# The last query block of two attention heads in one tile of 128 rows

## What was changed

For each pair, the 64 last queries of both heads are put under each other in one tile of 128 rows (`q_rest`, head 0 in columns 0 to 63 of rows 0 to 63, head 1 in columns 64 to 127 of rows 64 to 127, zeros elsewhere). The scores of this block are six matmuls on 128 rows in one piece, s4, instead of two pieces with six on 64 rows each; s5 is taken out of the tables, and the other entries stay in their slots. Bias, exponential and sum are one operation on 128 rows and 576 columns each in place of two on 64 rows; the weights of w4 are transposed in five operations instead of ten. The causal mask of the block is a product with a 0/1 tile and the addition of a tile of zeros and 1e9, instead of a select by index. q is transposed in five tiles of 128 rows instead of six of 96, split as 384 and 256 columns instead of 288 and 288. The inverse sums of the block are laid out by a copy of their own, and its outputs are scaled by an operation for each head. The loads of q and of the sums by key are four transfers per pair instead of two; the copy `cum_qp` on GpSimd falls away. The program is built with `dynamic_dma_scratch_size=1024`, which was not set before.

```diff
+            def load_q(pair):
+                for h in range(2):
+                    one = qh[pair * 2 + h, 0:AT[FULL], :].rearrange("(t x) d -> x t d", x=P)
+                    sp.dma_start(q_raw[:, :, h, :], one).then_inc(q_in, 16)
+                    sp.dma_start(q_rest[h * REST:(h + 1) * REST, h, :], qh[pair * 2 + h, AT[FULL]:S, :])\
+                        .then_inc(q_in, 16)
...
+                    one = cum_dram[pair * 2 + h:pair * 2 + h + 1, 0:AT[FULL]]
+                    sp.dma_start(cum_k[:, h, :], one.to_broadcast([P, AT[FULL]])).then_inc(cum_in, 16)
+                for h in range(2):
+                    one = cum_dram[pair * 2 + h:pair * 2 + h + 1, :]
+                    sp.dma_start(cum_k_rest[h * REST:(h + 1) * REST, :], one.to_broadcast([REST, S]))\
+                        .then_inc(cum_rest_in, 16)
...
+                if i == FULL:
+                    pool.wait_ge(cum_rest_in, (p + 1) * 32)
                 if p:
                     for name in (("w0",), ("w1",), ("w2a", "w2b"), ("w3a", "w3b"), ("w4a", "w4b"))[i]:
                         pool.wait_ge(t_filled[T_BANK[name]], T_NTH[p - 1, name])
+                if i == FULL:
+                    nc.gpsimd.tensor_scalar(z_rest[:], cum_k_rest[:], -1.0, cum_q_rest[:, p:p + 1], ALU.mult,
+                                            ALU.add).then_inc(bias_raw, 1)
+                    pool.wait_ge(bias_raw, p * NBLK + i + 1)
+                    diag = z_rest[:, AT[FULL]:S]
+                    nc.gpsimd.tensor_tensor(diag, diag, keep_rest[:], ALU.mult).then_inc(rest_kept, 1)
+                    pool.wait_ge(rest_kept, p + 1)
+                    nc.gpsimd.tensor_tensor(diag, diag, mask_rest[:], ALU.add).then_inc(bias_ready, 1)
+                    return
...
+                if part:
+                    done = nc.gpsimd.tensor_copy(inv_rep[:, 1, :, :].rearrange("p h d -> p (h d)"),
+                                                 z_inv[:, FULL, 0:1].to_broadcast([P, 2 * D]))
+                done.then_inc(inv_spread, 1)
...
+                    if piece == "q":
+                        for m, tile in enumerate(((0, 1, 2), (3, FULL))[t]):
+                            block = q_rest[:] if tile == FULL else q_raw[:, tile, :, :]
+                            done = nc.tensor.transpose(t_bank[t][:, m * P:(m + 1) * P],
+                                                       block.rearrange("p h d -> p (h d)"), ident[:])
+                        done.then_inc(t_filled[t], 1)
+                        continue
...
-                          "s3": [(3, 0, AT[4], 0)], "s4": [(4, 0, HALF, 0)], "s5": [(4, HALF, S, 0)]}[piece]
+                          "s3": [(3, 0, AT[4], 0)], "s4": []}[piece]
...
+                if piece == "s4":
+                    for m, (a, b) in enumerate(((0, 0), (1, 0), (0, 1))):
+                        for half in range(2):
+                            done = nc.tensor.matmul(s_bank[half][:, 0:HALF], q_t[:, a, AT[FULL]:Q_COLS],
+                                                    k_t[:, b, half * HALF:(half + 1) * HALF], start=m == 0, stop=m == 2)
+                            if m == 2:
+                                done.then_inc(s_filled[half], 1)
...
                 i, heads, first, end = HOLDS[name]
-                for h in heads:
-                    pe.wait_ge(exp_done[h], p * NBLK + i + 1)
+                for h in heads[:1] if i == FULL else heads:
+                    pe.wait_ge(exp_done[h], p * (NBLK - h) + i + 1)
                 bank_free(p, name)
                 pe.sem_inc(passed["pe"], 1)
-                r = SIZE[i]
+                r = P
+                if i == FULL:
+                    heads = (0,)
...
-                for h in range(2):
-                    act.wait_ge(s_read[h], p * S_PARTS + Z_DONE[i])
+                for h in range(1 if i == FULL else 2):
+                    act.wait_ge(s_read[1 if i == FULL else h], p * S_PARTS + Z_DONE[i])
                     w = z_view(h, i)
-                    nc.scalar.activation(w, w, ACT.Exp, bias=z_min[0:SIZE[i], h, i:i + 1], scale=-1.0,
-                                         accum_out=z_sum[0:SIZE[i], p % 2, i, h:h + 1]).then_inc(exp_done[h], 1)
+                    nc.scalar.activation(w, w, ACT.Exp, bias=z_min[:, h, i:i + 1], scale=-1.0,
+                                         accum_out=z_sum[:, p % 2, i, h:h + 1]).then_inc(exp_done[h], 1)
...
+            def add_bias_rest(p):
+
+                for half in range(2):
+                    dve.wait_ge(s_filled[half], (p + 1) * S_USES)
+                    dve.wait_ge(bias_ready, p * NBLK + NBLK)
+                    if half:
+                        dve.wait_ge(s_read[0], (p + 1) * S_PARTS)
+                    dve.sem_inc(passed["dve"], 1)
+                    cols = z_rest[:, half * HALF:(half + 1) * HALF]
+                    col = FULL if half else NBLK
+                    nc.vector.tensor_tensor_reduce(
+                        out=cols, in0=s_bank[half][:, 0:HALF], in1=cols, scale=1.0,
+                        scalar=z_min[:, 0, NBLK:NBLK + 1] if half else HUGE, op0=ALU.add, op1=ALU.min,
+                        accum_out=z_min[:, 0, col:col + 1]).then_inc(s_read[half], 1)
...
-                x = x_all[:, x_part(p, part)]
-                nc.vector.tensor_tensor(x, x, t_bank[bank][:, 0:PART_W[part]], ALU.mult).then_inc(t_free[bank], 1)
+                x, w = x_all[:, x_part(p, part)], min(PART_W[part], AT[FULL] - PART_AT[part])
+                done = nc.vector.tensor_tensor(x[:, 0:w], x[:, 0:w], t_bank[bank][:, 0:w], ALU.mult)
+                if part:
+                    for h in range(2):
+                        own = x_all[h * D:(h + 1) * D, x_part(p, part)][:, w:w + REST]
+                        inverse = t_bank[bank][h * D:(h + 1) * D, w + h * REST:w + (h + 1) * REST]
+                        done = nc.vector.tensor_tensor(own, own, inverse, ALU.mult)
+                done.then_inc(t_free[bank], 1)
...
-                    if piece == "s5":
-                        add_bias(p, 4, 5, 0, HALF, S, 6)
```

More of the change, by code:

```diff
@@ L32 @@
 SIZE = [AT[i + 1] - AT[i] for i in range(NBLK)]
-Z_AT = [sum(AT[1:i + 1]) for i in range(NBLK + 1)]
-Z_COLS = Z_AT[NBLK]
+FULL = NBLK - 1
+Z_AT = [sum(AT[1:i + 1]) for i in range(NBLK)]
+Z_COLS = Z_AT[FULL]
+Q_COLS = NBLK * P
 PARTS = [(0, 3), (3, NBLK)]
@@ L138 @@
 T_NTH, SPLIT_NTH, T_TOTAL = count_t_uses()
-S_USES, S_PARTS = 5, 6
-S_FREE = {"s1": 0, "s2": 2, "s3": 3, "s4": 4, "s5": 5}
-Z_DONE = [1, 2, 3, 4, 6]
+S_USES, S_PARTS = 4, 5
+S_FREE = {"s1": 0, "s2": 2, "s3": 3, "s4": 4}
+Z_DONE = [1, 2, 3, 4, 5]
 def reach(step, per_step, n):
@@ L291, in rwkv_mixer_kernel @@
         one_mu = sb("small", 0, "one_mu", [P, 2, CT])
-        cum_q = sb("small", 0, "cum_q", [P, NBLK, 2 * PAIRS])
-        cum_qp = sb("small", 0, "cum_qp", [P, NBLK, 2])
+        cum_q = sb("small", 0, "cum_q", [P, FULL, 2 * PAIRS])
+        cum_q_rest = sb("small", 0, "cum_q_rest", [P, PAIRS])
+        keep_rest = sb("small", 0, "keep_rest", [P, REST])
+        mask_rest = sb("small", 0, "mask_rest", [P, REST])
         z_min = sb("small", 0, "z_min", [P, 2, NBLK + 1])
@@ L296, in rwkv_mixer_kernel @@
         z_inv = sb("small", 0, "z_inv", [P, NBLK, 2])
-        q_raw = sb("att", 0, "q_raw", [TR, 6, 2, D])
+        q_raw = sb("att", 0, "q_raw", [P, FULL, 2, D])
+        q_rest = sb("att", 0, "q_rest", [P, 2, D])
         k_raw = sb("att", 0, "k_raw", [TR, 6, 2, D])
         v_raw = sb("att", 0, "v_raw", [P, NBLK, 2, D])
-        q_t = sb("att", 0, "q_t", [P, 2, S], F32R)
+        q_t = sb("att", 0, "q_t", [P, 2, Q_COLS], F32R)
         k_t = sb("att", 0, "k_t", [P, 2, S], F32R)
         v_hl = sb("att", 0, "v_hl", [P, NBLK, 2, 2, D], F32R)
-        cum_k = sb("att", 0, "cum_k", [P, 2, S])
+        cum_k = sb("att", 0, "cum_k", [P, 2, AT[FULL]])
+        cum_k_rest = sb("att", 0, "cum_k_rest", [P, S])
         z = sb("att", 0, "z", [P, 2, Z_COLS])
+        z_rest = sb("att", 0, "z_rest", [P, S])
         p_t = sb("att", 0, "p_t", [P, 2, 2, 3 * PART_W[0]], F32R)
@@ L358, in rwkv_mixer_kernel @@
         ident_ready, x_zero, sums_set = sem("ident_ready"), sem("x_zero"), sem("sums_set")
+        mask_made, mask_set, rest_set = sem("mask_made"), sem("mask_set"), sem("rest_set")
+        keep_spread, rest_kept = sem("keep_spread"), sem("rest_kept")
         s_loaded, s_relu, zero_set = sem("s_loaded"), sem("s_relu"), sem("zero_set")
@@ L362, in rwkv_mixer_kernel @@
         q_in, k_in, v_in, cum_in = sem("q_in"), sem("k_in"), sem("v_in"), sem("cum_in")
-        v_hi, v_split, qp_copied = sem("v_hi"), sem("v_split"), sem("qp_copied")
+        cum_rest_in = sem("cum_rest_in")
+        v_hi, v_split = sem("v_hi"), sem("v_split")
         bias_raw, bias_ready = sem("bias_raw"), sem("bias_ready")
@@ L389, in z_view @@
         def z_view(h, i):
-            return z[0:SIZE[i], h, Z_AT[i]:Z_AT[i + 1]]
+            return z_rest[:] if i == FULL else z[:, h, Z_AT[i]:Z_AT[i + 1]]
         def by_key(part, hl):
```

(68 more changed lines are left out.)

44 lines of the change are left out of this document (19 added, 25 removed).

## The computation

```python
# q, k, v: (4, 8, 576, 64), s: (4, 8, 576), all float32
scores = scale * np.matmul(q, k.transpose(0, 1, 3, 2))
cum    = np.cumsum(np.maximum(s, 0.0), axis=-1)
bias   = -(cum[:, :, :, None] - cum[:, :, None, :])
scores = np.where(causal, -1e9, scores + np.minimum(bias, 0.0))
scores = scores - np.max(scores, axis=-1, keepdims=True)
attn   = np.exp(scores)
attn   = attn / (np.sum(attn, axis=-1, keepdims=True) + 1e-9)
x = np.matmul(attn, v)             # then laid out as (4, 576, 512)
# x -> gated layer (w_k, w_v, w_r; widths 512 and 1024) -> mixer (w_tok1, w_tok2, w_ch1, w_ch2)
```

## Where the time went without the edit

| | before |
|---|---|
| median of three runs | 922.92 us |
| profiled execution, its span | 920.5 us |
| PE busy | 875.0 us (95%), 5797 matmuls and transposes |
| DVE busy | 515.2 us (56%) |
| ACT busy | 377.8 us (41%) |
| POOL busy | 396.7 us (43%) |
| share of the chain that ended last | PE 76%, issue 7%, POOL 7%, DVE 5%, ACT 4% |

### Its profile

The page is one execution under the profiler, slowest core; times in us unless marked ns, Lnnn a source line. Parts: engine busy times, 40 slices in busy tenths (PEclk is TensorE's granted clock), DMA queues, the critical chain, the costliest instruction groups (busy, mean ns, idle before and its releaser), DMA issues.

```text
span 920.5 us, 16464 instructions
## 1 busy us (share of the span) xinstructions
PE 875.0 (95%) x5797; PEld 769.7 (84%) x5797; DVE 515.2 (56%) x1193; ACT 377.8 (41%) x950; POOL 396.7 (43%) x684
## 2 busy tenths in 40 slices
PE   5876889999999999999999999999999999999998
PEld 4665678888899988998899997888888888888898
DVE  3667577878878788788766754124322422242232
ACT  2575576557565675656634442121111112111111
POOL 4575888766967769677755615400000000000000
PEclk9997799999999999999999999999999999999999
DMA  4661212141131320413013114100110020010010
GB/s 103 196 182 39 64 42 52 28 104 40 45 100 27 86 58 20 98 46 87 1 46 154 46 53 163 51 1 1 46 52 1 23 75 1 1 47 1 1 46 24
DMA packets 79968, 51.74 MB, mean 56 GB/s; under 512 B 60240, under 2 KB 69072, under 8 KB 79888
## 3 DMA queue, kind: packets, MB, share of 16 engines
q1 hardware_dynamic: 79888, 50.70, 19.0%
HBM read 41.17 MB, written 9.51 MB: 55 GB/s over the span
## 4 chain that ended last, share of the span: by engine, by line
PE 76%; issue 7%; POOL 7%; DVE 5%; ACT 4%; DMA 1%; SPq 1%; DVEq 0%; POOLq 0%; ACTq 0%
PE psum L174 57%; PE psum L782 6%; PE psum L738 4%; PE psum L753 3%; POOL sq L661 2%; ACT z L970 2%; POOL v_hl L584 1%; PE psum L719 1%; DVE p_t L1174 1%; DVE z L1156 1%; POOL z L598 1%; PE psum L763 1%; POOL k_lo L665 1%; PE psum L849 1%; PE psum L836 1%
## 5 line engine op out<-in xcount | busy, mean ns | idle before, releaser
L1314 DVE SCALAR_TENSOR_TENSOR hid_lo<-psum,hid_hi 128x512 fp32r<-128x512 f32 (+1 forms) x60 | 38.3, 638 | 154.5 <-ACT hid_hi L1081 154.5
L1081 ACT ACTIVATE hid_hi<-psum 128x512 fp32r<-128x512 f32 (+1 forms) x60 | 33.3, 555 | 201.5 <-PE psum L174 201.5
L598 POOL TENSOR_SCALAR z<-cum_k,cum_qp 128x128 f32<-128x128 f32 (+4 forms) x160 | 92.5, 587 | 47.5 <-DMA cum_k<-cum_scratch 34.7
L970 ACT ACTIVATE z<-z,z_min 128x128 f32<-128x128 f32 (+4 forms) x160 | 95.0, 596 | 36.2 <-DVE z_min L1156 36.0
L174 PE MATMUL psum<-u_hi,c_hi 128*128 128x512 f32 (+1 forms) x240 | 90.3, 376 | 0.0
L174 PE MATMUL psum<-hid_hi,c_hi 128*128 128x512 f32 (+1 forms) x240 | 90.0, 375 | 0.0
L174 PE MATMUL psum<-hid_hi,c_lo 128*128 128x512 f32 (+1 forms) x240 | 88.6, 369 | 0.0
L174 PE MATMUL psum<-u_hi,c_lo 128*128 128x512 f32 (+1 forms) x240 | 88.6, 369 | 0.0
L174 PE MATMUL psum<-hid_lo,c_hi 128*128 128x512 f32 (+1 forms) x240 | 88.6, 369 | 0.0
L174 PE MATMUL psum<-u_lo,c_hi 128*128 128x512 f32 (+1 forms) x240 | 88.6, 369 | 0.0
L1156 DVE CUSTOM_DVE_ANT_0 z<-psum,z 128x128 f32<-128x128 f32 (+4 forms) x160 | 70.5, 478 | 24.8 <-PE psum L738 18.1
(11 more groups left out here) (131 smaller groups left out, 2171.9 us busy)
## 6 DMA issues: line engine op xcount, KB each, us to landing
cum_k<-cum_scratch SPq DMA_DIRECT2D x32, 288.0 KB, 3.6
q_raw<-in_q SPq DMA_DIRECT2D x32, 144.0 KB, 2.6
k_raw<-in_k SPq DMA_DIRECT2D x32, 144.0 KB, 3.0
mixed_scratch<-gate SPq DMA_DIRECT2D x32, 144.0 KB, 1.8
x_t<-mixed_scratch SPq DMA_DIRECT2D x8, 576.0 KB, 4.6
out<-o_sb SPq DMA_DIRECT2D x18, 256.0 KB, 2.0
v_raw<-in_v SPq DMA_DIRECT2D x32, 128.0 KB, 2.3
c_raw<-in_moe_w_ch SPq DMA_DIRECT2D x4, 768.0 KB, 6.5
```

What stands on the lines that cost most here:

```text
L598: done = nc.gpsimd.tensor_scalar(z_view(h, i), cum_k[0:r, h, 0:n], -1.0, cum_qp[0:r, i, h:h + 1], ALU.mult, ALU.add)
L970: nc.scalar.activation(w, w, ACT.Exp, bias=z_min[0:SIZE[i], h, i:i + 1], scale=-1.0, accum_out=z_sum[0:SIZE[i], p % 2, i, h:h + 1]).then_i ...
L1081: nc.scalar.activation(hid[f % 3][0][:, 0, 0:WIDTH[j]], s_bank[f % 2][:, 0:WIDTH[j]], ACT.Relu)\
L1314: nc.vector.scalar_tensor_tensor(lo, s_bank[f % 2][:, 0:WIDTH[j]], 0.0, hi.bitcast(F32), ALU.max, ALU.subtract).then_inc(hid_lo, 1)
```

## Measured

About level: a run takes 0.46% more time than it did.

The changed kernel takes 927.14 us (median of 20 runs, 922.64 to 931.25), the kernel before 922.94 us (median of 20, 920.35 to 930.16). The ratio is 1.0046 with a 95% interval of 1.0029 to 1.0063: slower by about 4.2 us, where 918.7 us was forecast.

The account below looks back on a forecast made before the run. The prediction took PE to bound the turns and delays between engines to count too in the first pairs; 3.7 us from PE's work over 16 pairs plus 0.5 us in the start made 4.2 us, so 918.7 us, range 914.0 to 923.0.

Parts of the forecast that it names:

- a gain of 0.5 us: First four pairs: about 1 us from a shorter chain, half taken back by q's longer first half and new set-up.
- Only time taken from PE counts: Turns of two pairs and a gated step: PE busy 49.29 of 50 us, DVE 41.12, so PE sets the pace.
- 3.7 of the forecast 4.2 us: PE work over 16 pairs, 0.23 us less each: scores 0.29 less, weight transposes 0.07 less, q's transposes 0.13 more.
- the 0.46 of the forecast: PE work saved in a turn of two pairs, forecast as 0.23 us less per pair.
- The missing step s5 may shorten the chain by 0.3 us each: First four pairs, no engine full: other engines' savings and the missing s5 shorten each pair's chain, about 1 us.
- The way to the other side: Longer first half of q and more, smaller transfers delay q and k; PE waits 0.5 us more per pair, about 927 us.
- The other engines' savings: Mostly off the path: ACT drops a 0.77 us exponential, DVE two 0.50 us additions, POOL a 0.85 us bias, partly paid back.

## Afterwards

### Why the prediction was wrong

**The main cause.** The kernel works through 16 pairs of attention heads. Its start is the time up to the first product of the gated layer, in which the first four pairs run; after it come turns, each of two pairs and one step of the gated layer. For a pair, w1 to w4 are the attention weights of its blocks of queries, which TensorE transposes and VectorE then splits off in their low parts. The change made the kernel slower in its start, where TensorE waits for other engines and where the forecast had a gain of 0.5 us. Of the 4.2 us at most 0.9 is seen behind it: from the first gated product to the end the kernel before takes 792.2 us and the changed one 793.1 and 792.0. The first gated product itself comes at 128.3 us before, and at 135.2 and 132.7 us in two traces after. The largest piece is the fourth pair, 3.5 us, and in it one mix of x on VectorE (a step ahead of the gated layer: x times a coefficient, plus a second tile). It works on two tiles in SBUF and takes about 0.5 us alone; before the change it took 1.99 us, with GpSimd at work on tiles in SBUF at the same time, and after the change 6.61 and 6.60 us, while four GpSimd operations went by. The low part of the weights w1 stands behind it in VectorE's order, and TensorE's wait for the banks that it frees grew from 1.60 to 7.24 us. Shown by taking it away: with three mixes one slot later, behind those low parts, this wait was 0.71 us, the changed kernel took 914.05 us and the kernel before, with the same edit, 915.09 us. So with the mixes out of the way no cost of the change is seen. With the mixes in place and two of the gated weights' splits on ScalarE and GpSimd moved instead, the mix fell to 2.28 us and the wait to 1.76 us. That alone did not bring the time back (926.97 us, ratio to the kernel before 1.0015, 0.9993 to 1.0038): the long mix of the third pair stayed, and the clock was low again in the fourth. Shown is therefore that the 4.2 us are there only while the three mixes stand in their old place, and not that this one mix makes them up.

The waits do not add up to the time one by one. In the fourth pair TensorE was idle for 12.8 us after the change and for 5.1 before, yet the stretch grew by 3.5 us only, because the kernel before did its work there in 23.1 us, at a mean granted clock of 0.74, and the changed one in 19.0 us, at 0.82. Little of that is work saved by the change: between two earlier pairs, both at full clock, TensorE's work took 16.9 us before and 16.7 after.

The Trainium skill, "SBUF — State Buffer", section "Who interferes with whom", says that a VectorE instruction with two inputs in SBUF contends with a GpSimd instruction that reads SBUF, and, of VectorE's two-port modes, that whoever issues first gets the shared pair of ports for the whole instruction. The traces agree: of the fifteen single mixes that took 1.7 us and more in the first 130 us of the eight traces, thirteen end 0.31 to 0.34 us behind the end of a GpSimd operation. They show besides that the loser can be passed over by several operations in a row (four, 6.6 us). VectorE's low parts of w1, with one input in PSUM, followed at once and took 1.01 us in both kernels, with GpSimd at work beside them.

**"Only time taken from PE counts" in a turn, since TensorE is busy 99% there.** This step, on which 3.7 of the forecast 4.2 us rested, failed: time was taken from TensorE, and more than forecast, and a turn became longer. TensorE's work in a turn (the time between the starts of its pieces, less the idle time that the trace records) fell from 58.44 to 57.50 us, 0.94 us and not the 0.46 of the forecast: the five weight transposes cost 0.46 us and not 0.68, the six scores 0.86 and not 0.79, and q 0.49 where it had cost 0.47. (The forecast took 0.135 us for a transpose from the chain, 0.81 us for six; from start to start in the timeline of the kernel before the same six take 0.63 us.) But its waits rose from 0.71 to 2.12 us, and the turn from 59.15 to 59.62. The waits of a later turn, before (timeline of PE):

```profile
220.73 1.83 PE L782 MATMUL psum<-p_t,v_hl 128*128 128x384 f32 x12 [0.33 <-POOL v_hl L584]
228.56 0.52 PE L763 MATMUL psum<-ident,inv_rep 128*128 128x128 f32 x3 [0.21 <-DVE p_t L1174]
250.79 1.06 PE L753 MATMUL psum<-ident,z 128*128 128x128 f32 x8 [0.18 <-issue]
```

and after:

```profile
226.75 1.85 PE L842 MATMUL psum<-p_t,v_hl 128*128 128x384 f32 x12 [0.38 <-POOL v_hl L616]
234.59 0.52 PE L823 MATMUL psum<-ident,inv_rep 128*128 128x128 f32 x3 [0.61 <-DVE p_t L1249]
248.97 0.96 PE L797 MATMUL psum<-k_t,q_t 64*128 64x512 f32 x6 [0.39 <-DVE z_min L1217]
257.61 1.06 PE L814 MATMUL psum<-ident,z 128*128 128x128 f32 x8 [0.95 <-issue]
```

The short waits of before, 0.2 to 0.3 us each, were the sign that could have been read: at these places TensorE already came too early, so that what it saves ahead of them can go into a longer wait. One stretch shows this: from the product with v to the first inverses it took 7.83 us before and 7.84 after, with 0.29 us less work between. Two attempts to win the turn back failed: with the two halves of the last block in two steps again a turn took 59.48 us, and with one scaling on VectorE instead of three (the last 64 queries of the second head then scaled by the first head's sums, and the mixes later) 59.53 against 59.58, the wait on the additions gone and the wait before w3 grown by as much. What exactly adds the 0.4 to 0.5 us to a turn was not settled. Little of it is left in the time from the first gated product to the end: the first turn went the other way (60.26 us before, 59.68 after), and what follows the start of the last gated step took 408.1 us before and 407.5 in both traces after, for which no run gives a reason.

**"The missing step s5 may shorten the chain by 0.3 us each" in the first four pairs, about 1 us, of which half is paid back.** (s5 was the second half of the last block's scores as a step of its own.) The sign was wrong. From pair 1 to pair 2, where no mix is long, it took 21.43 us before and 22.32 and 22.30 after: 0.9 us more, not 0.1 less. TensorE's waits show where: behind the low part of q 1.04 us instead of 0.84, before the first inverses 1.05 instead of 0.74, before the last block's scores 1.17 instead of 0.95, and before w2 a new one of 0.72. The last is that both halves are now added one after the other, the second waiting 0.29 us for the first one's minimum, ahead of the low part of w1: with the two halves in two steps again it was 0.30 us, and the stretch took 21.94 us. The rest was not tested apart.

**The way to the other side.** The prediction named longer chains through q, with about 927 us, as the way to a slower kernel. The time was right by luck, and the way only in part: lengthened chains cost about 0.9 us between the first pairs of the start, behind q 0.2 of it, and the largest piece was the blocked mix, which it did not have. The kernel before showed that mix's like: there two mixes together took 5.38 us at 69.58 us, and TensorE waited 4.97 us behind them. In a turn the waits did grow by more than the work saved (0.70 against 0.47 us per pair), but not before q and k.

**The other engines' savings** were sized rightly: one exponential of 761 ns in place of two of 766, one bias of 750 ns, two additions in place of four. No time of theirs is seen: even with the mixes out of the way the changed kernel was ahead by only 1.0 us, within the scatter. What they would be worth by themselves was not tested.

### What to carry to other kernels

An engine that is 99% busy and still waits 0.2 to 0.3 us at the same places in every turn may be in step with another one: look at what it waits for there before a saving in its work is counted as time. On VectorE and GpSimd read the longest single operations against their mean, and where one of VectorE's is many times its usual length, move it behind the work that TensorE waits for; here one line in a slot table was worth 7.8 us (915.09 against 922.93 us in the kernel before), nearly twice what the whole change was forecast to bring. And where a change may only have shifted such a meeting of two engines, give the same edit to the kernel before and to the changed one: here this took the difference from 4.2 us slower to 1.0 us faster, within the scatter.

### What the runs showed of the hardware

A VectorE operation of 0.5 us on two SBUF tiles took 6.61 us beside GpSimd operations that ran without a pause, and when it got in, the next GpSimd operation grew by about 0.2 us (xm_lo 1.00 against 0.78 us). At which end of a GpSimd operation it gets in did not follow from anything that the traces show: with the same four operations in a row it got in behind the first of them in the kernel before and with the halves in two steps, and behind the fourth in the changed kernel (6.61 and 6.60 us in two traces); with two of the gated weights' splits two slots later it got in behind the first operation too. This stays open.

Behind the wait of 7.24 us the granted clock was lower (mean 0.64 from 110 to 120 us, of 1.00 for 2.4 GHz), and the product of the fourth pair with v took 3.22 us, against 1.81 at full clock. But it is not the longer wait alone that brings this: the same product took 3.22 us too in the kernel before, behind waits of 1.60 us and less, where the clock had stood at its lower level (mean 0.51 from 90 to 100 us) while TensorE was busy for 9.59 of these 10 us; and with two of the gated weights' splits two slots later, behind waits of 2.26 and 1.76 us. The last microseconds before it do not tell the clock, and a shorter wait did not bring its whole length back (2.7 of 5.5 us).
